# Turning the hidden activations of a block in 64-row halves of the array, into four PSUM banks instead of two

### Which function is being tuned?

```python
for e in range(E):
    mask = e_idx == e
    if not mask.any():
        continue
    h = np.maximum(x[mask] @ w1[e], 0.0)       # 512 -> 1024
    ye = h @ w2[e]                             # 1024 -> 512
    out[mask] = gate_w[mask, None] * eom[mask, e, None] * ye
```

### What was edited?

Each turn of a 128 x 128 tile becomes two turns of 64 rows: rows 0 to 63 through the upper half of the array, rows 64 to 127 through the lower half, alternating. The two halves write to different banks, so the two parts of `hid` need four banks: the two of `psT` and the two of the second region of `psS`. ScalarE and VectorE read each part from two banks in the same order of elements as before by a pattern with one more dimension, and write `hth` and `htl` through the matching pattern. In `turn_hidden` TensorE gets a wait for the routing tables, which must have been read out of `psS`, and a semaphore increment between the waits and the first turn.

```diff
-    psH, psY, psXT, psHT = psS[:, 0, :], psO[:, 0, :], psO[:, 1, :], psT
+    psH, psY, psXT, psHT = psS[:, 0, :], psO[:, 0, :], psO[:, 1, :], (psT, psS[:, 1, :].rearrange("p (w n) -> p w n", w=2))
...
+    def halves(x, s):
+
+        return x[:, s * 4:s * 4 + 4, :].rearrange("p k (w n) -> p w k n", w=2)
+
+    def psHT_by(s):
+
+        return psHT[s][:, :, 0:4 * (P // 2)].rearrange("p w (k n) -> p w k n", k=4)
...
-                    act.activation(hth[:, s * 4:s * 4 + 4, :], psHT[:, s, :].rearrange("p (k n) -> p k n", k=4), ACT.Copy).then_inc(ht_hi, 1)
+                    act.activation(halves(hth, s), psHT_by(s), ACT.Copy).then_inc(ht_hi, 1)
...
-                    dve.tensor_tensor(htl[:, s * 4:s * 4 + 4, :], psHT[:, s, :].rearrange("p (k n) -> p k n", k=4),
-                                      hth[:, s * 4:s * 4 + 4, :].bitcast(F32), ALU.subtract).then_inc(ht_lo, 1)
+                    dve.tensor_tensor(halves(htl, s), psHT_by(s), halves(hth, s).bitcast(F32), ALU.subtract).then_inc(ht_lo, 1)
...
                 def turn_hidden(s):
+                    pe.wait_ge(list_ok, 2)
                     pe.wait_ge(hid_ok, b * 2 + s + 1)
+                    hold(pe, a.passed)
                     for j in range(4):
-                        last = pe.transpose(psHT[:, s, j * P:(j + 1) * P], hid[:, (s * 4 + j) * P:(s * 4 + j + 1) * P], a.ident[:, :])
+                        for w, rows in enumerate((slice(0, P // 2), slice(P // 2, P))):
+                            last = pe.transpose(psHT[s][:, w, j * (P // 2):(j + 1) * (P // 2)], hid[rows, (s * 4 + j) * P:(s * 4 + j + 1) * P], a.ident[rows, rows])
                     last.then_inc(h_tr, 1)
```

### Where does the old version spend its time?

How to read it: one execution, slowest core, us unless ns; L and a number is a source line. 1 busy time by engine, 2 the same in 40 slices (tenths; PEclk the granted TensorE clock), 3 DMA queues, 4 the chain that set the end, 5 groups by cost and what they waited for, 6 DMA issues and landing times. The chain is left out here.

```text
span 1033.5 us, 20652 instructions
## 1 busy us (share of the span) xinstructions
PE 951.3 (92%) x6821; PEld 753.9 (73%) x6822; DVE 481.4 (47%) x1085; ACT 443.4 (43%) x869; POOL 319.8 (31%) x361
## 2 busy tenths in 40 slices
PE   2899789999999998999999999999289999999996
PEld 0355556666666667999998989898277887888875
DVE  7888477777777775512111121211862415511123
ACT  3667267767777774312121212121343425522333
POOL 5000066766676762202020202020412212222221
PEclk8899899999999999999999999999589999999998
DMA  7442633634426213100000000130082514621111
GB/s 223 156 173 106 194 96 72 171 76 124 128 59 180 62 53 84 41 31 1 30 0 30 0 30 0 59 134 30 1 308 97 204 41 150 212 72 41 41 37 30
DMA packets 109795, 92.42 MB, mean 89 GB/s; under 512 B 66684, under 2 KB 84220, under 8 KB 109758
## 3 DMA queue, kind: packets, MB, share of 16 engines
q1 hardware_dynamic: 106238, 81.19, 25.4%
q0 software_dynamic: 3520, 10.75, 3.1%
HBM read 71.58 MB, written 21.12 MB: 90 GB/s over the span
## 5 line engine op out<-in xcount | busy, mean ns | idle before, releaser
L475 POOL TENSOR_TENSOR prob<-t,rinv 128x576 f32<-128x576 f32 x128 | 144.1, 1147 | 180.3 <-DVE rinv L586 175.4
L813 POOL TENSOR_TENSOR hlo<-prod,hhi 128x384 fp32r<-128x384 f32 x48 | 49.0, 1021 | 254.1 <-ACT hhi L832 254.1
L563 DVE CUSTOM_DVE_ANT_1 t<-psS,bias_t 128x576 f32<-128x576 f32 x144 | 104.6, 762 | 27.4 <-PE psS L631 16.0
L504 ACT ACTIVATE t<-t,tmin 128x576 f32<-128x576 f32 x144 | 110.0, 766 | 4.6 <-DVE tmin L563 3.0
L871 DVE TENSOR_TENSOR prod<-left,psS 128x384 f32<-128x384 f32 x48 | 26.6, 554 | 155.8 <-PE psS L924 155.8
L1284 DVE TENSOR_TENSOR htl<-psTO,hth 128x512 fp32r<-128x512 f32 x42 | 28.9, 690 | 145.7 <-ACT hth L1162 145.7
L924 PE MATMUL psS<-xhi,whi 128*128 128x384 f32 x384 | 82.5, 336 | 2.2 <-DVE xhi L858 2.2
L631 PE MATMUL psS<-k,q 64*128 64x288 f32 x512 | 82.6, 440 | 0.5 <-DVE tmin L563 0.2
L924 PE MATMUL psS<-xhi,wlo 128*128 128x384 f32 x384 | 82.0, 334 | 0.0
L924 PE MATMUL psS<-xlo,whi 128*128 128x384 f32 x384 | 81.9, 334 | 0.0
L693 PE MATMUL psTO<-pt,vraw 128*64 128x320 f32 (+1 forms) x512 | 79.3, 420 | 1.7 <-ACT xT L520 0.7
(11 more groups left out here) (187 smaller groups left out, 1914.1 us busy)
## 6 DMA issues: line engine op xcount, KB each, us to landing
xT<-in_moe_w SPq DMA_DIRECT2D x56, 512.0 KB, 5.5
bias_scratch<-bias_t SPq DMA_DIRECT2D x12, 886.5 KB, 3.9
qraw<-in_q SPq DMA_DIRECT2D x64, 128.0 KB, 2.3
bias_t<-bias_scratch SPq DMA_DIRECT2D x16, 288.0 KB, 3.5
x_scratch<-x SPq DMA_DIRECT2D x18, 256.0 KB, 2.0
kraw<-in_k SPq DMA_DIRECT2D x32, 128.0 KB, 2.2
vraw<-in_v SPq DMA_DIRECT2D x32, 128.0 KB, 2.2
bias_t<-bias_scratch SPq DMA_DIRECT2D x16, 256.0 KB, 4.0
```

Of the source, the lines that this page charges most:

```text
L475: pool.tensor_tensor(prob[:, w, e * S:(e + 1) * S], t[:, w, e, :], rinv[:, w, e:e + 1].broadcast_to([P, S]), ALU.mult).then_inc(normed, 1)
L504: act.activation(t[:, w, e, :], t[:, w, e, :], ACT.Exp, bias=tmin[:, w, e:e + 1], scale=-1.0, accum_out=rsum[:, w, e:e + 1]).then_inc(expe ...
L563: dve.tensor_tensor_reduce(out=t[:, w, e, :].rearrange("p (j a) -> p a j", a=2), in0=psS[:, e, :].rearrange("p (a j) -> p a j", a=2)[:, :, ...
L813: pool.tensor_tensor(hlo[:, f, :], prod[:, f % 2, :], hhi[:, f, :].bitcast(F32), ALU.subtract).then_inc(h_lo, 1)
```

### What were the times without the change?

| what | value |
| --- | --- |
| median of 3 runs | 1037.58 us (1037.0 to 1037.67) |
| the profiled execution, its own time | 1035.27 us |
| its span in the profile | 1033.5 us |
| TensorE busy, whole span | 951.3 us (92%) |
| TensorE busy, 885 to 1020 us (expert blocks) | 134.31 of 135.00 us, granted clock 1.00 |
| VectorE busy in the same stretch | 39.01 us |
| ScalarE busy in the same stretch | 53.45 us |

### What happened to the run time?

The edit cost 0.62% of the run time.

The changed kernel takes 1043.04 us (1041.71 to 1046.14), against 1037.58 us before (1036.5 to 1037.67): a ratio of 1.0062 with a 95% interval of 1.0043 to 1.008. It is slower, by 4.5 to 8.3 us. The prediction was faster, 1034.5 us, with a range up to 1039.0.

What follows compares the result with a forecast made beforehand. TensorE was taken to bound the expert stage; 0.20 us saved less 0.11 us for one exposed shape change, 36 times, is about 3 us, giving 1034.5 us, range 1030.2 to 1039.0 us.

Steps and rivals of the forecast that it cites:

- That TensorE sets the time in the expert stage: Expert stage: TensorE is busy 134.31 of 135.00 us, so time taken from the turns comes off the end.
- That a group of four pairs of half turns takes about 0.24 us instead of 0.44: Hidden-activation turns: at the attention stage's rate, halves save 0.20 us a group, at most 7.2 us over 36 groups.
- That only one change of shape for a group is exposed, at 0.11 us, with the way in hidden behind the matmul that runs before it: Edges of each group: only the change from halves back to whole array costs time, 0.11 us a group.
- a gain of 0.09: Each group of hidden-activation turns: 0.20 us saved less 0.11 us for one shape change, 0.09 us net.
- the row that was read: Attention stage: lone half at 300.10 us, 128*64 matmuls 0.17 us later; a pair takes 0.06, so about 0.11 us a change.
- The count: Expert stage: 144 turns of the hidden activations, in 36 groups of four.
- That ScalarE's and VectorE's copies stay as they were: Copies of the turned hidden parts: as many elements moved as before, so no change in time.
- That the added wait and increment are free: In front of each group: they are passed while matmuls still run, so they add no time.
- The way to the other side that was named: Group edges: both shape changes and the increment's delay exposed, 0.08 us more for each of 36 groups; slower given chance 0.19.

### Why was the prediction wrong?

The main cause of the slowdown is the change of the array's shape, from the whole array to its two 64-row halves and back, around each of the 42 groups of turns. It costs about 0.34 us for a group, more than the 0.19 us that turning by halves saves. A single pair of half turns put among whole turns, and read by nobody, made the kernel 1.43% slower (1052.51 against 1037.14 us), while a single whole turn in its place, to one of the two spare banks that the pair writes, made it 0.41% slower (1041.45 us).

**That TensorE sets the time in the expert stage: right.** In the changed kernel a block went from 12.55 to 12.85 us in the chain of waits, and 0.15 us for each of 42 groups is 6.3 us, where the measured ratio of 1.0062 (1.0043 to 1.008) stands for 4.5 to 8.3 us.

**That a group of four pairs of half turns takes about 0.24 us instead of 0.44: right.** With every pair made twice the group took 0.64 us instead of 0.40, and the block with its two groups 13.35 instead of 12.85 us: 0.062 us for a pair, 0.25 us for four. The two halves do run side by side, at the rate read from the attention stage.

**That only one change of shape for a group is exposed, at 0.11 us, with the way in hidden behind the matmul that runs before it: wrong, and this is the step that failed.** Both ways are exposed. In the changed kernel the first load of weights of a group starts together with its matmul, after 0.36 us in which nothing is loaded, where before it started 0.23 us ahead; and the first load behind the group is not ahead of its matmul either. By the starts, the four matmuls ahead of the group take 1.03 us instead of the 0.94 that they take elsewhere, and the group with the four matmuls behind it 1.44 us where its pairs and they need 0.25 + 0.94. So 0.09 us are lost ahead of the group and 0.25 us from its first start on: 0.34 us, three times what was put in. The sum with that is 0.44 us for four whole turns against 0.25 + 0.34 us for the halves, a loss of 0.15 us and not a gain of 0.09.

The Trainium skill, on the page TensorEngine Tiling (Array Packing), in Key Properties, says that changing the tiling mode, and not just the tile, drains TensorE. That rule gives no time, and the trace fits it: starts come late at both edges of each group, by 0.34 us together. The emptying itself is not to be seen, since the ends of matmuls are modelled, and no run shows how much of the 0.34 us is the emptying of the array and how much the load of weights that is no longer done ahead.

**Why the row that was read misled.** The price of 0.11 us was taken from one place in the attention stage, where a lone half turn is followed by matmuls in 128*64 shape, 0.17 us later. That sees one edge, and only up to the first start behind it, which is no full price: with whole turns the first matmul behind a group starts 0.36 us after the group's first turn, though the group costs 0.44 us. And in the attention stage a turn of one tile of queries has nine pairs, so a fixed cost is spread over a longer row. The loads of weights there, at the next change of shape, from 128*64 back to 64*128, show a like sign:

```profile
301.50 0.79 PEld L631 LDWEIGHTS psS<-k,q 64*128 64x128 f32 x8 [0.49 <-issue]
```

This load starts with its matmul, at 301.50 us, after 0.49 us without any load; between the 512-column matmuls of the expert stage the next load starts 0.23 us ahead of its matmul.

**The count was off as well.** The prediction took 36 groups from a stretch that began at 795 us; the whole trace has 168 turns, which are 42 groups in 21 blocks. That would have raised the forecast gain, so it did not cause the error of sign.

**That ScalarE's and VectorE's copies stay as they were: right.** Reading each part from two banks, ScalarE's copy still takes 0.60 us (0.598 and 0.596 by bank, 0.597 before) and VectorE's subtraction 0.69 us (0.692 and 0.690, 0.690 before).

**That the added wait and increment are free: right.** With both put in front of the whole turns of the kernel before, it took 1036.76 against 1036.62 us, a ratio of 1.0001 (0.9991 to 1.001). With both taken away from in front of the half turns, a block took 12.86 us, as against 12.85.

**The way to the other side that was named**, both changes exposed, with 0.28 us against 0.20 saved and 1040.5 us in all, had the mechanism of the edges. It laid part of it to the increment, which costs nothing, and its price was too low by 0.06 us a group.

### What carries over to other kernels?

Turning by 64-row halves pays by the turn, 0.11 us for a whole one against 0.062 us for a pair here, and costs by the visit, about 0.34 us for leaving the whole-array shape and coming back between matmuls of 512 columns. By these numbers, an estimate, a group needs more than 0.34 / 0.048, about 7, turns in a row to break even, and four lose. Before changing the shape of one step, look at the shapes of its neighbours, and measure the price of the edge with one dummy instruction of the new shape among the old: a row of the kernel in which all neighbours have the new shape does not show it.

### What did the runs show of the hardware that had not been expected?

One pair of half turns among whole turns of 128 columns costs 0.35 us in the block's time; its 0.062 us taken off, 0.29 us are for the two changes of shape, which is little less than the 0.34 us among matmuls of 512 columns. So a long matmul ahead of the change did not hide it here.

A wait in the wrong place cost about as much as the change under study: waiting for the routing tables once ahead of the expert loop delayed its first matmuls by 7.0 us (39.4 instead of 32.4 us after the bilinear stage's last turn), while the same wait in front of each of the 42 groups cost nothing. With an extra pair of half turns in each group, moving the wait from the one place to the other took the kernel from 1058.57 to 1052.51 us.
